# First layer's operand sums and splits moved a few positions in a static schedule

**Profiler page.** How to read it: one execution, slowest core, us unless ns; L and a number is a source line. 1 busy time by engine, 2 the same in 40 slices (tenths; PEclk the granted TensorE clock), 3 DMA queues, 4 the chain that set the end, 5 groups by cost and what they waited for, 6 DMA issues and landing times.

```text
span 1676.5 us, 26402 instructions
## 1 busy us (share of the span) xinstructions
PE 1652.3 (99%) x9926; PEld 1510.4 (90%) x9926; DVE 1162.3 (69%) x1749; ACT 614.9 (37%) x1056; POOL 591.3 (35%) x470
## 2 busy tenths in 40 slices
PE   7999999999999999999999999999999998999999
PEld 6999999999988888888888988988998988999999
DVE  6687677767576778787776575546555568877775
ACT  5543333333233233333333333323333334344432
POOL 3554323332102224342246744556455553000000
PEclk9999999999999999999999999999999999999999
DMA  7675446544553354344342322232321244434441
GB/s 250 211 230 181 160 158 199 172 148 158 203 177 89 119 177 119 114 125 126 113 141 80 111 91 106 82 134 88 107 96 62 105 134 160 141 129 151 147 138 56
DMA packets 151743, 230.07 MB, mean 137 GB/s; under 512 B 11840, under 2 KB 75840, under 8 KB 151616
## 3 DMA queue, kind: packets, MB, share of 16 engines
q1 hardware_dynamic: 151616, 228.38, 41.3%
HBM read 143.39 MB, written 84.93 MB: 136 GB/s over the span
## 4 chain that ended last, share of the span: by engine, by line
PE 89%; DVE 5%; POOL 3%; issue 1%; ACT 1%; DMA 1%; SPq 0%; DVEq 0%; POOLq 0%; ACTq 0%
PE bank L1814 15%; PE bank L1816 15%; PE bank L1815 15%; PE bank L1900 7%; PE bank L1902 7%; PE bank L1901 7%; PE bank L1990 5%; PE bank L1991 5%; PE bank L1992 5%; PE bank L1788 2%; PE bank L1807 2%; DVE TAR L1438 1%; PE bank L1803 1%; PE bank L1835 1%; PE bank L1836 1%
## 5 line engine op out<-in xcount | busy, mean ns | idle before, releaser
L1814 PE MATMUL bank<-TR,SW 128*128 128x512 f32 (+1 forms) x840 | 308.6, 367 | 0.3 <-DVE TR L1553 0.3
L1816 PE MATMUL bank<-TR,SW 128*128 128x512 f32 (+1 forms) x840 | 308.7, 368 | 0.0
L1815 PE MATMUL bank<-TR,SW 128*128 128x512 f32 (+1 forms) x840 | 308.6, 367 | 0.0
L1814 PE MATMUL bank<-TAR,SA 128*128 128x288 f32 x784 | 250.1, 319 | 3.0 <-DVE TAR L1438 3.0
L1815 PE MATMUL bank<-TAR,SA 128*128 128x288 f32 x784 | 231.1, 295 | 0.0
L1816 PE MATMUL bank<-TAR,SA 128*128 128x288 f32 x784 | 230.6, 294 | 0.0
L1900 PE MATMUL bank<-GH,W 128*128 128x512 f32 x576 | 224.2, 389 | 0.5 <-DVE GH L1458 0.5
L1902 PE MATMUL bank<-GH,W 128*128 128x512 f32 x576 | 224.2, 389 | 0.0
L1901 PE MATMUL bank<-GH,W 128*128 128x512 f32 x576 | 224.2, 389 | 0.0
L1145 ACT ACTIVATE GH<-g 128x512 fp32r<-128x512 f32 x144 | 91.1, 633 | 241.7 <-DVE g L1453 161.7
L1990 PE MATMUL bank<-SW,OA 128*128 128x256 f32 x630 | 179.0, 284 | 0.2 <-DVE SW L1627 0.2
(11 more groups left out here) (176 smaller groups left out, 3342.4 us busy)
## 6 DMA issues: line engine op xcount, KB each, us to landing
h_scratch<-hb SPq DMA_DIRECT2D x128, 288.0 KB, 2.7
hst<-h_scratch SPq DMA_DIRECT2D x144, 256.0 KB, 2.7
araw<-a_scratch SPq DMA_DIRECT2D x18, 1536.0 KB, 6.7
a_scratch<-group SPq DMA_DIRECT2D x72, 256.0 KB, 2.0
xst<-xn_scratch SPq DMA_DIRECT2D x10, 1024.0 KB, 5.1
xn_scratch<-x SPq DMA_DIRECT2D x9, 1024.0 KB, 5.4
a_scratch<-group SPq DMA_DIRECT2D x48, 192.0 KB, 1.9
out<-ost SPq DMA_DIRECT2D x36, 256.0 KB, 2.0
```

The source lines that it names most:

```text
L1814: nc.tensor.matmul(ps[:, 0:w], w_hi[:, cc], x_hi[:, c], start=opens and c == 0, stop=False, skip_group_check=True)
L1815: nc.tensor.matmul(ps[:, 0:w], w_lo[:, cc], x_hi[:, c], start=False, stop=False, skip_group_check=True)
L1816: last = nc.tensor.matmul(ps[:, 0:w], w_hi[:, cc], x_lo[:, c], start=False, stop=c == 1, skip_group_check=True)
```

**Starting point.**

- median of 3 runs: 1675.47 us (1675.41 to 1677.18)
- profiled execution, its own time: 1678.25 us
- span of the profile: 1676.5 us
- granted TensorE clock, mean: 0.998
- PE / PEld busy: 1652.3 (99%) / 1510.4 (90%) us
- DVE / ACT / POOL busy: 1162.3 / 614.9 / 591.3 us
- 220 to 280 us: PE / DVE / ACT / POOL busy of 60 us: 59.51 / 41.81 / 21.90 / 19.65 us
- 460 to 520 us: PE busy of 60 us: 60.00 us

**Task.**

```python
q_s = exp(q - max(q, -1)); q_s /= sum(q_s, -1) + 1e-9        # q, k, v: 8 x 8 x 576 x 64
k_s = exp(k - max(k, 2));  k_s /= sum(k_s, 2) + 1e-9
kv  = einsum('bhsd,bhse->bhde', k_s, v)
x   = einsum('bhsd,bhde->bhse', q_s, kv)                     # then 4608 tokens x 512
h   = x @ w_in; x = (relu(h) ** 2) @ w_out                   # 512 -> 2048 -> 512
xn  = x / sqrt(mean(x * x) + 1e-6) * rms_g
out = (silu(xn @ w_gate) * (xn @ w_val)) @ moe2_w_out        # 512 -> 1536 -> 512
```

**Change tried.** T1 is now split ahead of T2. T3 is rounded at position 53 in place of 55 and its remainder taken at 54 in place of 57; T4 is rounded at 54 in place of 60 (62 for the first batch) and its remainder taken at 55 in place of 62 (64). GpSimd makes the two sums of T4 at position 52, ahead of the subtraction of the next unit, in place of 57 (60). The first attention unit of a batch has its base at 8 in place of 6, in all batches but the first; the other three stay at 17, 28 and 39.

```diff
-SPLIT_A = (B11, T2, T1, B21, T3, T4, B22)
+SPLIT_A = (B11, T1, T2, B21, T3, T4, B22)
...
-UNIT_BASE = [[10, 22, 33, 44]] + [[6 + 11 * c for c in range(KC)]] * (B - 2)
+UNIT_BASE = [[10, 22, 33, 44]] + [[8, 17, 28, 39]] * (B - 2)
...
-add_batches(ACT_AT, "split", [(B11, 28), (T2, 49), (T1, 51), (B21, 52), (T3, 55)], [(T4, 62), (B22, 64)], [(T4, 60), (B22, 63)])
-add_batches(DVE_AT, "split", [(B11, 29), (T2, 50), (T1, 52), (B21, 53), (T3, 57)], [(T4, 64), (B22, 66)], [(T4, 62), (B22, 65)])
-add_batches(POOL_AT, "sum", [(T1, 30), (T2, 47), (T3, 51)], [(T4, 60)], [(T4, 57)])
+add_batches(ACT_AT, "split", [(B11, 28), (T1, 49), (T2, 51), (B21, 52), (T3, 53), (T4, 54)], [(B22, 64)], [(B22, 63)])
+add_batches(DVE_AT, "split", [(B11, 29), (T1, 50), (T2, 52), (B21, 53), (T3, 54), (T4, 55)], [(B22, 66)], [(B22, 65)])
+add_batches(POOL_AT, "sum", [(T1, 30), (T2, 47), (T3, 51), (T4, 52)], [], [])
```

**Effect.** The kernel needs nearly the same time, 0.28% less.

| | before | changed |
|---|---|---|
| median | 1676.86 us (13 runs) | 1672.47 us (13 runs) |
| ratio, 95% interval | | 0.9972 [0.9965, 0.9979] |
| span of the profile | 1676.5 us | 1672.5 us |
| TensorE's waits for DVE TAR L1438, 30 to 460 us | 3.0 us in 7 | none |
| PE busy, 220 to 280 us | 59.51 us | 60.00 us |

A forecast was written before the change was run, and what follows sets the result against it. TensorE was taken as the limit, waiting for remainders that VectorE writes. Removing seven stalls and giving back some made 1675.5 - 5.3 + 1.8 = 1672.0 us, range 1669.8 to 1675.4.

The forecast's parts named there:

- The main cause: At TensorE's first-layer products: it waits seven times, 3.0 us in all, each time for a remainder that VectorE writes.
- a stall costs more than its recorded idle time: At T3's product: 0.79 us between two starts and 0.23 us to the next, so about 0.76 us lost.
- the list of the seven stalls: TensorE's first-layer stalls: T3's in batches one to six and T4's in the first; the change takes up all.
- What would be given back: Moved splits, sums and unit meet deadlines with 0 to 0.5 us spare; some batches keep 0.2 to 0.5, about 2 us.
- The way to the other side: VectorE's evacuation behind T3 or Q0's normalisation late, 1 us beyond the old stall in six batches: 1679 us; slower: chance 0.05.
- the upper bound of 5.3 us: TensorE's seven first-layer stalls at their full cost make 5.3 us; their recorded idle time makes 3.0 us.

**Why the prediction was right, and where it was off.**

**The main cause was as predicted.** The prediction held that TensorE stood for an operand of the first layer that VectorE wrote too late. So it was: at every boundary between batches TensorE waited for T3's remainder, the low part of the operand of product T3, which stood in VectorE's list behind the next attention unit's two maxima, its sum and its reciprocal. At the boundary looked at it ran from 265.93 to 267.62; TensorE's last matmul ahead of it had started at 266.89, the next one started at 267.68. After the change it ended at 261.72, 3.0 us before its product began. Between two fixed matmuls of TensorE's stream that have five boundaries between them, 293.77 us passed before and 290.74 after the change. With only T3 rounded at 53 and its remainder taken at 54 it was 291.05 us, so this one part gives 2.72 of the 3.03 us, and the kernel took 1673.97 us (ratio 0.9981 [0.9971, 0.9990]).

**That a stall costs more than its recorded idle time** held, but it was mis-sized: 0.49 us are recorded at a boundary, 0.76 were counted from the distances between starts, 0.61 came back. Two small new delays make up most of the difference: the second matmul of product B21 comes 0.18 us behind the first in place of 0.13, as B21 waits for ScalarE's copy, and an attention unit's kv product starts 0.24 us behind its forerunner (269.24 to 269.48) where it was 0.16 us.

**The step that failed is the list of the seven stalls.** They were taken for T3's in six batches and T4's in the first, each worth the same 0.76 us. In the trace of before the seventh is the product one place later, B22, with 0.15 us recorded, and T3's in the first batch has 0.38 in place of 0.49; beside them in the same batch TensorE stood 1.0 us at the kv product, which the prediction left out. ScalarE had T4's rounding ahead of its copy of the transposes Q0, whose bank this product needs, and stood there until GpSimd had made T4's sums at 99.51. With T3 moved alone this wait grew to 1.5 us and ate the first batch's gain (23.70 to 23.59 us from the first batch's T3 to the third unit's transpose). With T4's rounding put two positions later in that batch as well, it vanished: 22.32 us, and the kernel took 1672.78 us, as fast as the change within the intervals. So the first batch gave 1.1 us in the whole change (23.70 to 22.60), mostly for another reason than the one forecast: the wait at the kv product is gone, as it also was when only T4's sums were made sooner. Two stalls of 0.76 us had been counted for that batch, so that 1.1 us came back there is partly luck.

**What would be given back** was put at 0.2 to 0.5 us in some batches, about 2 us in all (the sum used 1.8). At the five boundaries only 0.05 and 0.08 us came back, the two delays above. The first batch kept one stall of the size forecast: T3's product starts at 96.64, 0.42 us behind the transpose ahead of it in place of 0.03, when VectorE's evacuation of T2's product has ended (96.50). The total of 4.4 us by the medians (4.1 us between fixed matmuls, from the first batch's T3 on) lies midway between the 3.5 us forecast and the upper bound of 5.3 us.

**The way to the other side was real but lay mostly elsewhere.** The prediction feared that VectorE's evacuation behind T3 would come too late for T4 of the old batch, or the normalisation too late for the transposes Q0. No trace shows either wait at the boundaries. In the first batch, where no T4 and B22 of an old batch stand ahead of T3, a late evacuation does hold T3's product: it starts 0.42 us behind the transpose, as told above, and with the unit's base back at 6 a wait of 0.98 us. The tight chain at the boundaries is: T1's remainder, GpSimd's two sums of T4, ScalarE's rounding of T4, ScalarE's copy of a product out of the bank that B21 needs. In the changed kernel that copy ends at 262.13 and B21 starts at 262.30. With the unit's base back at 6, ScalarE's exponential comes ahead of the copy and waits for a subtraction that GpSimd does behind T4's sums: B21 lost 1.0 us at the boundary looked at, five boundaries took 298.06 us, and the kernel took 1681.01 us. With only T4's sums moved it took 1693.10 us, of which about 1.5 us are a lower granted clock behind one of the waits. With T2 split ahead of T1 again, all else as changed, it took 1674.33 us. The early sums are thus paid for by the later unit and by T1's earlier split. With the base moved alone the boundaries gained 2.15 us and the first batch lost 2.51 in the profiled execution, about 1.6 of it by a granted clock that fell to 0.50 behind a wait of 2.17 us; the median was 1676.22 us, no change.

**Contention.** GpSimd's normalisation ran from 265.75 to 267.01 us, VectorE's remainder, which the trace has from 265.93, ended at 267.62, 0.61 us after it; without GpSimd the same operation takes 0.75 us. The Trainium skill, page "SBUF — State Buffer", section "SBUF: two separate sides", says of the port pair that these two engines share that whichever starts first holds it for the whole instruction and the other is fully blocked; this includes VectorE's operations with two inputs in SBUF, against a GpSimd operation that reads SBUF. By that rule the remainder would end its own 0.75 us behind GpSimd's, however long the two overlapped. The trace agrees but for 0.14 us: the overlap was 1.08 us here and 0.32 us in the changed kernel (258.87 to 259.19), and the remainder ended 0.61 us behind GpSimd's operation both times. An estimate from these rows: with its own 0.75 us the remainder that started at 265.93 would have ended at 266.68, ahead of the place at 267.02 where TensorE wanted it. So the old stall needed both the late place and GpSimd beside it; no run took away GpSimd's part alone.

**What to carry to other kernels.**

In a static schedule, an operation whose consumer is near belongs ahead of work that is wanted later. Look at every copy that frees a bank, and show that each wait ahead of it on its engine ends in time. Here a sum that came early on GpSimd held TensorE for 2.6 us, as it delayed a subtraction, and with it an exponential that ScalarE has ahead of such a copy. Move one thing at a time and measure between marks in the matmul stream. Here an edit in two parts gave what the edit in four parts gave, and of the four parts one alone cost 16 us and one alone changed nothing.

**What was not expected of the hardware.**

A later start can give back most of itself. T4's first sum on GpSimd took 1.89 us when it began beside VectorE's remainder of T2 and 1.43 us when it began after it, so a start 0.67 us later in the schedule cost 0.2 us at the product. A wait recorded as 0.49 us gave back 0.61 us when it was removed, net of two new delays: the time between the two starts was 0.66 us above the usual 0.13, and the matmul behind came another 0.10 us late. A wait can also slow the work behind it, but not each time. Of five waits of 2.6 us, alike to 0.01 us, in the kernel with only T4's sums moved, one was followed by 3.1 us of matmuls 0.24 us apart (217.11 to 220.23, granted clock 0.61 from 218 to 221 us), and it cost about 1.5 us more than the others.
